# An opening reordered: long products of cleared columns, own sums moved forward, folds spread out

### What does this kernel compute?

```python
def _attn_ref(r, k, v, w, u):                       # B, H, S, D = 4, 8, 768, 48
    state = np.zeros((B, H, D, D))
    for t in range(S):
        kt, vt, rt = (k[:, :, t], v[:, :, t], r[:, :, t])
        cur = np.einsum('bhd,bhe->bhde', u[None] * kt, vt)
        y[:, :, t] = np.einsum('bhd,bhde->bhe', rt, state + cur)
        state = w[None, :, :, None] * state + np.einsum('bhd,bhe->bhde', kt, vt)

def _moe_ref(x, w1, w2, w3, w_out):                 # 3072 tokens, 384 -> 768 -> 384
    h = np.maximum(np.maximum(x @ w1, x @ w2), x @ w3)
    return h @ w_out

def _moe2_ref(x, w_gate, w_noise, noise, w1, w2):   # 8 experts, 384 -> 1024 -> 384
    logits = x @ w_gate
    noisy_logits = logits + np.log1p(np.exp(x @ w_noise)) * noise
    ...
    for e in range(E):
        for k in range(2):
            mask = top2[:, k] == e
            h = np.maximum(x[mask] @ w1[e], 0.0)
            out[mask] += top2_w[mask, k, None] * (h @ w2[e])
```

### What was edited?

TensorE: the 22 turns of the identity become 4 products of 384 columns of a cleared `state[0]` and 3 turns; 4 turns are put ahead of the own sums of chunk 0 and 3 (in bank 6) ahead of the products of chunk 1. The own sums of chunk 2 go ahead of the outputs of chunk 1, and VectorE's `own_weights(0, 2)` moves ahead of `states(0, 1)` to match. The folds, before in pieces of one, two and three slices of weights behind `outputs(0, 2)`, now go two slices ahead of `outputs(0, 2)`, one between `turn_y(0, 1)` and `turn_y(0, 2)`, and three after it. ScalarE splits the first piece of weights (`split_piece_high(0)`) ahead of the rows of chunk 1.

```diff
--- before.py
+++ after.py
@@ -930,9 +930,9 @@
             rows_of_y(0, 0)
             own_weights(0, 1)
             masks(0, 2)
+            own_weights(0, 2)
             states(0, 1)
             rows_of_y(0, 1)
-            own_weights(0, 2)
             split_y_low(0, 0, 3)
             rows_of_y(0, 2)
             split_y_low(0, 1, 4)
@@ -1282,9 +1282,9 @@
             keep_turned(0)
             keep_turned(1)
             split_y_high(0, 0, 3)
+            split_piece_high(0)
             split_y_high(0, 1, 4)
             split_y_high(0, 2, 0)
-            split_piece_high(0)
             keep_folded()
             fade(0, 2)
             split_piece_high(1)
@@ -1518,35 +1518,40 @@
                     turn_early(0)
                 x_product(i, 2)
 
-            def keep_turning(n):
+            def keep_turning(n, bank):
 
                 for _ in range(n):
-                    pe.transpose(ps[7][:, 0:P], ident[:, :], ident[:, :])
+                    pe.transpose(ps[bank][:, 0:P], ident[:, :], ident[:, :])
 
             pe.wait_ge(const_ok, 1)
-            keep_turning(22)
+
+            for _ in range(4):
+                pe.matmul(ps[7][:, 0:DM], ident[:, :], state[0][:, :, :].rearrange("p q n -> p (q n)"), start=True, stop=True)
+            keep_turning(3, 7)
             pe.wait_ge(wkn_ok, 1)
             for p in range(PAIRS):
                 mm = pe.transpose(ps[0][:, p * P:(p + 1) * P], wkn[:, p, :], ident[:, :])
             mm.then_inc(nat_mm, 1)
             products(0, 0)
+            keep_turning(4, 7)
             own_sums(0, 0)
+            keep_turning(3, 6)
             products(0, 1, 1)
             outputs(0, 0)
             products(0, 2)
             own_sums(0, 1)
             turn_wo(0)
             turn_wo(1)
+            own_sums(0, 2)
             outputs(0, 1)
-            own_sums(0, 2)
             pe.wait_ge(mask_ok, 6)
             turn_y(0, 0, 3)
+            pe.wait_ge(gate_in, 16)
+            fold(0, range(2))
             outputs(0, 2)
             turn_y(0, 1, 4)
-            pe.wait_ge(gate_in, 16)
-            fold(0, range(1))
+            fold(0, range(2, 3))
             turn_y(0, 2, 0)
-            fold(0, range(1, 3))
             fold(1, range(3))
             pe.wait_ge(fold_ok, 1)
             period(0, 0, 1, True, False, first=True)
```

### What does the profiler show before the change?

One profiled execution on the slowest core, in us unless ns is written; L12 is line 12 of the kernel. 1 busy time (PEld: TensorE's weight loads), 2 busy tenths in 40 slices (PEclk: granted clock), 3 DMA queues, 4 the chain that ended last, 5 costly groups with the idle time before them and its releaser, 6 DMA issues. The chain is left out here.

```text
span 887.2 us, 19589 instructions
## 1 busy us (share of the span) xinstructions
PE 872.6 (98%) x6566; PEld 855.1 (96%) x6567; DVE 451.0 (51%) x1100; ACT 271.2 (31%) x520; POOL 385.2 (43%) x380
## 2 busy tenths in 40 slices
PE   7999999999999999999999999999999999999996
PEld 6999999999999999999999999999999999999996
DVE  6675555636564564646573564352525335264322
ACT  3442322223231233215314342331414233143210
POOL 5245244244253534325444555454534435355442
PEclk9899999999999999999999999999999999999999
DMA  9595212222122221023215622624326252442221
GB/s 229 132 293 138 68 51 64 60 58 58 57 57 61 57 64 37 2 92 97 46 46 190 176 77 50 187 61 142 116 60 199 70 180 73 137 135 69 64 78 52
DMA packets 103765, 86.08 MB, mean 97 GB/s; under 512 B 60634, under 2 KB 93090, under 8 KB 103696
## 3 DMA queue, kind: packets, MB, share of 16 engines
q1 hardware_dynamic: 82704, 31.56, 15.0%
q0 software_dynamic: 12416, 26.28, 9.6%
q10 hardware_dynamic: 8576, 27.33, 9.5%
HBM read 70.46 MB, written 21.35 MB: 103 GB/s over the span
## 5 line engine op out<-in xcount | busy, mean ns | idle before, releaser
L1413 PE MATMUL ps<-yh,wh 128*128 128x384 f32 x432 | 148.7, 344 | 1.7 <-ACT x_sb L1196 1.3
L1304 ACT ACTIVATE gh<-ps 128x384 fp32r<-128x384 f32 x136 | 66.9, 492 | 264.6 <-PE ps L1415 264.6
L1415 PE MATMUL ps<-yh,wl 128*128 128x384 f32 x432 | 145.5, 337 | 0.0
L1414 PE MATMUL ps<-yl,wh 128*128 128x384 f32 x432 | 145.4, 337 | 0.0
L1413 PE MATMUL ps<-xgh,w1h 128*128 128x384 f32 (+1 forms) x456 | 145.0, 318 | 0.0
L1415 PE MATMUL ps<-xgh,w1l 128*128 128x384 f32 (+1 forms) x456 | 145.0, 318 | 0.0
L1414 PE MATMUL ps<-xgl,w1h 128*128 128x384 f32 (+1 forms) x456 | 144.9, 318 | 0.0
L1060 DVE SCALAR_TENSOR_TENSOR gl<-ps,gh 128x384 fp32r<-128x384 f32 x136 | 75.8, 557 | 126.8 <-ACT gh L1304 126.8
L1413 PE MATMUL ps<-w2h,gh 128*128 128x384 f32 x408 | 138.2, 339 | 0.6 <-DVE gl L1054 0.6
L1414 PE MATMUL ps<-w2l,gh 128*128 128x384 f32 x408 | 136.5, 335 | 0.0
L1415 PE MATMUL ps<-w2h,gl 128*128 128x384 f32 x408 | 136.5, 335 | 0.0
(11 more groups left out here) (200 smaller groups left out, 1497.1 us busy)
## 6 DMA issues: line engine op xcount, KB each, us to landing
ew_raw<-ew ACTq DMA_DIRECT2D x28, 768.0 KB, 4.6
v_sb<-vN SPq DMA_DIRECT2D x24, 192.0 KB, 3.3
out<-zrow SPq DMA_DIRECT2D x1, 4608.0 KB, 16.3
x_rows<-x_sb ACTq DMA_DIRECT2D x8, 576.0 KB, 3.6
kn_sb<-kN SPq DMA_DIRECT2D x20, 192.0 KB, 2.8
k_raw<-kT SPq DMA_DIRECT2D x48, 72.0 KB, 2.7
wraw<-moe_w SPq DMA_DIRECT2D x6, 576.0 KB, 6.9
e_raw<-ew SPq DMA_DIRECT2D x4, 768.0 KB, 5.0
```

What stands on the lines that cost most here:

```text
L1304: act.activation(gh[:, f, :], ps[f % 4][:, 0:T], ACT.Relu).then_inc(gh_ok, 1)
L1413: pe.matmul(o, ah, bh, start=start, stop=False)
L1414: pe.matmul(o, ah, bl, start=False, stop=False)
L1415: return pe.matmul(o, al, bh, start=False, stop=stop)
```

### How long did it take before?

| | before |
|---|---|
| time, median of 3 runs | 889.2 us (886.41 to 889.5) |
| the profiled execution's own time | 889.12 us |
| its span | 887.2 us |
| PE busy | 872.6 us (98%) |
| PE weight loads | 855.1 us (96%) |
| DVE busy | 451.0 us (51%) |
| ACT busy | 271.2 us (31%) |
| POOL busy | 385.2 us (43%) |

### What was expected?

TensorE was taken to bound the kernel, busy 872.6 of 887.2 us. Gains of 2.5 + 3.4 less 1 and 0.3 make 4.6 us, so 889.2 - 4.6 = 884.6 us, between 882.2 and 888.8.

### Did it help?

About level: a run takes 0.47% less time than it did.

The kernel after takes 883.25 us (median of 6 runs, 882.68 to 884.22), beside 888.67 us for the kernel before in the same comparison (6 runs, 886.41 to 889.5). The ratio is 0.9953, with a 95% interval of 0.9935 to 0.997. Timed again later on another occasion it took 884.35 us (12 runs, 883.94 to 885.9) beside 886.79 us (23 runs, 884.95 to 890.3), ratio 0.9974 (0.996 to 0.9988). Both intervals are clear of 1; the size of the gain differs because the kernel before spreads widely, and the experiments show why. The same kernel also differs by some 1 us between the occasions (883.25 and 884.35 us here), so a time of an experiment is read beside the kernel before of its own occasion, as a ratio, and not beside 883.25 us.

The account below looks back on a forecast made before the run.

Parts of the forecast that it names:

- the early pace: Opening from 4.1 us: long products may bring TensorE's fast pace by 10 us; 2.5 us of gain pass on.
- the low clock behind the folds: Opening's end, 34 to 42 us: folds spread between outputs may keep the granted clock from falling; 3.4 us gained.
- a wait for VectorE: Second group of hidden products: a faster TensorE reaches the wait for VectorE's first hidden maximum sooner; 1 us subtracted.
- the last folds: End of the opening: the last 18 folds, still in one run, may cost 0.3 us.
- The start: Time of the kernel before from which the forecast subtracted its gain: 889.2 us.

### Why was the prediction right, and where its reasons were not?

**The outcome and its main cause.** The forecast was 884.6 us (882.2 to 888.8), and 883.25 us was measured, a gain over 888.67 us in the same comparison with a ratio of 0.9953 (0.9935 to 0.997). The main cause is that TensorE spends less of the opening at half pace. In the first trace of each kernel the opening, up to the products of the next chunk in period 0, ends at 42.44 us instead of 47.62, and all that follows takes 840 us in each of 14 traces of 11 different kernels, within 0.7 us. TensorE's rows in these two traces say why: in the kernel before it ran at half pace from 4.1 to about 24.0 us (16 products in 2.08 us at 10.98), and in the kernel after it was at full pace by 10.5 us (1.16 us).

**What the opening's pace does in the kernel before is chance, and the change makes it steadier.** This is what the forecast did not see. It read from one trace that the 22 turns of the identity never bring the fast pace. But of three traces of the unchanged kernel, one was slow from 4.1 to about 24.0 us; one was fast by 10.5 us, fell to a granted clock of 0.50 (1.2 GHz) in the second of two waits for VectorE of 1.01 and 0.83 us, and stayed there until 24.0 us; and one, fast by 10.5 us too, was slow again for only 3.3 us, from 15.3 to 18.6. The first two ended at 889.1 and 889.6 us, the third at 884.85. Of 74 runs of the kernel before beside the experiments, 39 lie above 888.3 us (mean 889.3, the upper group) and 35 below 888.0 (mean 885.9, the lower group). The 18 runs of the kernel after lie between 882.68 and 885.9 us (mean 884.1). Its mean gain over all 74 is 3.5 us, of which 1.8 us stand against the lower group and the rest is the upper group taken away. Against the 23 runs timed beside 12 of the 18, on one occasion, it is 2.7 us, and 1.3 against their lower group. What is gained against the lower group is of the size of what the folds give, 1.4 us below.

**How near the forecast came, and why that is luck in part.** The sum was 2.5 us for the early pace, 3.4 for the low clock behind the folds, 1 off for a wait for VectorE, 0.3 off for the last folds: a gain of 4.6. In the traces the next chunk starts at 47.62 us before, at 43.85 with the folds alone put back, and at 42.44 after. So the early part gave 3.8 us and the folds 1.4, with no stall. The terms were off by more than the sum, and their errors cancelled. The start was lucky too: 889.2 us is a time of the upper group. The same 4.6 us taken from the lower group's mean of 885.9 would have given 881.3 us, below every run of the kernel after.

**Which part does it.** The seven turns put into the waits for VectorE (four ahead of the own sums of chunk 0, three ahead of the products of chunk 1) take the upper group away. With them and the 22 turns at the start, 0 of 22 runs were above 887 us (12 with these turns alone, median 884.99 us; 10 with all of the change but the long products, median 883.94 us). The long products take most of it away as well. In the kernel before with them alone in place of the 22 turns, 1 of 12 runs was above 888.3 us, against 20 of the 31 of the kernel before beside it; with all of the change but the seven turns it was again 1 of 12. But they are not as sure: of these 24 runs 4 were at 887.7 us or more, up to 890.38. Why they help is open, for the traces don't show them to bring the pace better than the turns do: the products of chunk 0, near 10.5 us, ran at the fast pace in all nine traces that had products of cleared columns, and in four of the five with the 22 turns. Twelve products of 128 columns did as well as four of 384 (884.55 us), so it isn't their length. Beside the seven turns the long products add nothing that the times show (883.94 us without them). That a pace which is late to rise comes sooner through the seven turns is likely, but no trace caught it.

**The folds.** The forecast put 3.4 us on the low clock behind a run of 16-column folds. The mechanism held and the amount did not: the forecast took all of it as won, and 1.7 us of loss were left in the first trace of the kernel after and none in the second. Over all traces, with 30 folds in one run the loss was 3.4 us in five and 1.7 in one; with at most 18 it was 1.7 us in three and none in five. With the folds put back alone, the hidden products start at the same time (31.56 us against 31.53), the clock's loss is 3.4 us again, and the next chunk starts 1.4 us later; the time was 885.29 us (ratio to the kernel before 0.9962, 0.9947 to 0.9976).

**The early half.** The forecast let 2.5 us pass, an estimate that no row stood behind, because VectorE ends the queries of chunk 1 at 14.14 us whatever TensorE does. That reason held: with TensorE fast by 10.5 us, in the second trace of the kernel before, they ended at 14.03 us. The hidden products started 4.1 us sooner in the traces compared, and 0.7 us sooner than in the third trace of the kernel before. So the term was too small for the upper group and too large against the third trace, one of the lower group.

**The stall for VectorE.** The forecast took off 1 us, because a faster TensorE reaches the wait for the first hidden maximum sooner. In the first trace of the kernel after there was none: at half pace TensorE came late enough. In the second, with the clock at 1.00, it waited 0.61 us, and when its start was moved to 30.78 us by an earlier weight split, 1.2 us. The 1.7 us of clock are therefore worth only about 0.5 us at the next chunk (42.44 against 41.99 us), and nothing that the span shows (881.7 against 882.1 us).

**The order.** The own sums of chunk 2 ahead of the outputs of chunk 1 are worth nothing that a trace shows: with them put back, the way from the turns of the output weights to the first hidden product is 12.68 us, as in the kernel after.

**Two paces and no fixed history.** The traces show a granted clock of 0.50 or 1.00, products at 2.08 or 1.16 us for the same 16, and three histories in three traces of one kernel. The Trainium skill, on the page "TensorE: Matmul & The Clock Gate", section "What's actually happening", says the same: TensorE's clock has two levels, 1.2 and 2.4 GHz, and the same kernel shows a different number of slow matmuls from run to run. The two groups of the kernel before lie 889.3 - 885.9 = 3.4 us apart, 0.4% of the time. The same section puts the cost of the slow start at less than 1% of a typical span, and the distance here agrees with that. It can still be larger than the change that one wants to measure.

**What stays open.** No run tells how the loss is shared between the two kinds of slow opening in the upper group; by their mean clocks, 26 of the 39 runs (0.988 to 0.990) are like the second trace and 13 (0.994) like the first, but only one trace of each was seen. The two groups touch nearly (887.97 and 888.34 us), so a single run between them can't be placed. That the waits are what lets the clock fall is argued from two traces of the kernel before, in one of which the fall came 1.2 us after the wait. Two traces of other kernels without the seven turns kept the pace through like waits of 0.83 to 0.94 us. In all nine traces with the seven turns the granted clock stayed at 1.00 up to 26 us, and in the kernel after TensorE still stood idle for 1.08 us ahead of the products of chunk 2.

### What carries over to other kernels?

Before reading a pace from one trace, look at whether the kernel's own times fall in groups; here one trace of three would have told another story, and a change of 0.4% is as large as the distance between them. In an opening in which the matrix engine waits a microsecond here and there for another engine, cheap products put into those waits cost 0.3 us at most here and took the longest times away (0 of 22 above 887 us). When a stretch becomes faster, find the next wait behind it first: a weight piece split sooner made one wait 0.3 us shorter (0.61 to 0.34) and the next one 0.6 us longer (0.61 to 1.2).

### What did the runs show of the hardware?

The granted clock can fall while TensorE counts as busy all the time: the run of 30 folds of 16 columns took 3.42 us in one trace and 3.60 to 4.65 us in five others, in which the clock went to the 1.2 GHz level within the run. In the kernel with the seven turns alone PE was busy for all of the 2 us from 28 to 30, inside the run, and the granted clock of that stretch was 0.78. With at most 18 folds in one run the clock fell behind them in three traces and stayed at 1.00 in five.

The column of the granted clock shows 1.00 until the first change that is recorded. In the first trace of the kernel before it was 1.00 from 4 to 22 us, while 16 products took 2.08 us, the same as in another trace with a recorded clock of 0.50. The duration of a known group of products is the safer reading.
